# Attention with top-32 selection: two of three softmax divisions on VectorE instead of ScalarE, behind the 32nd best

**Trace summary.** One profiled execution on the slowest core, in us unless ns is written; L12 is line 12 of the kernel. 1 busy time (PEld: TensorE's weight loads), 2 busy tenths in 40 slices (PEclk: granted clock), 3 DMA queues, 4 the chain that ended last, 5 costly groups with the idle time before them and its releaser, 6 DMA issues.

```text
span 957.1 us, 18470 instructions
## 1 busy us (share of the span) xinstructions
PE 902.5 (94%) x5132; PEld 691.4 (72%) x5133; DVE 673.5 (70%) x2379; ACT 642.3 (67%) x1462; POOL 656.1 (69%) x639
## 2 busy tenths in 40 slices
PE   5598999999999999999999999999999999999997
PEld 2254857668595776858677685957785998998996
DVE  6898899889898898978988888987612621251211
ACT  3698889789887889879897898877723322242221
POOL 7999998978987899878889789874562312222221
PEclk9999999999999999999999999999999999999999
DMA  7621212221121222122122212201043061106110
GB/s 245 211 58 46 59 43 70 96 71 52 58 59 42 69 59 69 44 61 65 43 61 56 64 49 68 59 26 35 26 138 110 13 222 65 44 33 231 54 55 33
DMA packets 69275, 70.88 MB, mean 74 GB/s; under 512 B 15456, under 2 KB 50560, under 8 KB 69184
## 3 DMA queue, kind: packets, MB, share of 16 engines
q1 hardware_dynamic: 65264, 59.44, 20.4%
q0 software_dynamic: 3920, 10.40, 3.4%
HBM read 59.05 MB, written 10.76 MB: 73 GB/s over the span
## 4 chain that ended last, share of the span: by engine, by line
PE 76%; ACT 11%; POOL 6%; issue 4%; DMA 1%; SPq 0%; DVE 0%; POOLq 0%; ACTq 0%
PE m_ps L1492 19%; PE m_ps L1574 11%; PE m_ps L1518 9%; PE s_ps L1557 7%; PE t_ps L1449 6%; PE m_ps L1506 6%; PE o_ps L1465 5%; PE s_ps L1432 3%; ACT probs L1004 3%; PE o_ps L1557 3%; POOL scores L846 2%; ACT probsT L1038 2%; PE s_ps L1426 2%; ACT below L986 1%; PE t_ps L1426 1%
## 5 line engine op out<-in xcount | busy, mean ns | idle before, releaser
L846 POOL TENSOR_TENSOR scores<-scores,below 128x576 f32<-128x576 f32 x144 | 182.9, 1290 | 88.7 <-ACT below L986 88.6
L1213 DVE MAX8 top<-upper 128x8 f32<-128x288 f32 x572 | 227.2, 447 | 0.3 <-issue 0.3
L1492 PE MATMUL m_ps<-xT,w_sb 128*128 128x192 f32 x1152 | 203.0, 329 | 3.5 <-ACT xT L1045 2.9
L1492 PEld LDWEIGHTS m_ps<-xT,w_sb 128*128 128x128 f32 x1152 | 185.3, 190 | 10.1 <-ACT xT L1045 6.4
L1215 DVE MATCH_REPLACE8 upper<-top,upper 128x288 f32<-128x288 f32 x429 | 185.8, 444 | 0.2 <-issue 0.2
L1038 ACT COPY probsT<-t_ps 128x384 f32<-128x384 f32 x240 | 107.6, 501 | 34.6 <-PE t_ps L1449 34.6
L1449 PEld LDWEIGHTS t_ps<-ident,probs 128*128 128x128 f32 x720 | 85.7, 141 | 49.3 <-ACT probsT L1038 23.6
L1449 PE MATMUL t_ps<-ident,probs 128*128 128x128 f32 x720 | 104.3, 276 | 15.8 <-ACT probsT L1038 15.1
L994 ACT ACTIVATE probs<-scores,shift 128x576 f32<-128x576 f32 x144 | 112.1, 787 | 10.4 <-issue 6.3
L1213 DVE MAX8 top<-lower 128x8 f32<-128x288 f32 x286 | 111.0, 445 | 0.0
L986 ACT ACTIVATE below<-scores,steep_kth 128x576 bf16<-128x576 f32 x144 | 109.3, 777 | 2.2
(11 more groups left out here) (214 smaller groups left out, 1703.6 us busy)
## 6 DMA issues: line engine op xcount, KB each, us to landing
k_sb<-keys_t SPq DMA_DIRECT2D x48, 288.0 KB, 2.6
v_sb<-values SPq DMA_DIRECT2D x48, 256.0 KB, 2.7
raw<-e_w SPq DMA_DIRECT2D x12, 1024.0 KB, 5.2
maxout_rows<-x_rows SPq DMA_DIRECT2D x18, 256.0 KB, 2.2
q_sb<-queries_t SPq DMA_DIRECT2D x48, 64.0 KB, 2.5
w_sb<-w SPq DMA_DIRECT2D x2, 1536.0 KB, 8.6
q_rest<-queries_t SPq DMA_DIRECT2D x96, 16.0 KB, 2.3
v_sb<-values SPq DMA_DIRECT2D x48, 32.0 KB, 2.7
```

The costliest lines, as they stand in the source:

```text
L846: nc.gpsimd.tensor_tensor(scores[:, r % RING, i, :], scores[:, r % RING, i, :], below[:, i, :], ALU.subtract).then_inc(masked_ready, 1)
L1213: nc.vector.max(best, src).then_inc(topk_step, 1)
L1492: ins = nc.tensor.matmul(dst[:, a * BLK:(a + 1) * BLK], w_sb[:, w, c, (first + a) * P:(first + a + 1) * P], xT[:, m % 2, c, b % SPAN * BLK ...
```

**Timings so far.**

- median of 3 runs: 958.43 us (957.02 to 960.77)
- time of the profiled execution: 958.72 us
- its span: 957.1 us
- busy in the span: PE, DVE, ACT, POOL: 902.5, 673.5, 642.3, 656.1 us

**Reference program.**

```python
scores = scale * np.matmul(q, k.transpose(0, 1, 3, 2))            # (4, 8, 576, 576)
kth = np.partition(scores, -top_k, axis=-1)[..., -top_k:-top_k + 1]   # top_k = 32
scores = np.where(scores >= kth, scores, -1000000000.0)
scores = scores - np.max(scores, axis=-1, keepdims=True)
attn = np.exp(scores)
attn = attn / (np.sum(attn, axis=-1, keepdims=True) + 1e-09)
x = np.matmul(attn, v)                                            # then tokens x (heads * 64)
h = np.maximum(np.maximum(x @ w1, x @ w2), x @ w3)
x = h @ w_out
# then: 8 experts, the best one for each token, relu(x @ w1[e]) @ w2[e], weighted by its gate
```

**Modification.** The divisions of the second and third tile of each round (all but the last round) move from ScalarE (`nc.scalar.mul`) to VectorE (`tensor_scalar` by the inverse). VectorE now does sum, inverse and these two divisions in one place, after the 32nd best of the following round; before, sum and inverse stood in the midst of the search chain (from the fourth round on). GpSimd still divides the first tile, now behind `fold_rest`. TensorE waits for both semaphores as before, with its counts rewritten.

```diff
--- before.py
+++ after.py
@@ -57,14 +57,13 @@
 REST_TILE = 2
 FOLD_BUFS = 3
 FOLD_OPS = 3
+GPSIMD_TILES = 1
 KEYS_OF_BATCH = PPB
 
 THIS_ROUND = {"scalars": 8, "under0": 8, "under1": 9}
-NEXT_ROUND = {"under2": 2, "exp0": 2, "exp1": 4, "exp2": 4, "divide1": 8, "divide2": 8}
+NEXT_ROUND = {"under2": 2, "exp0": 2, "exp1": 4, "exp2": 4}
 RECTIFY_AT = 8
-STEPS = ("scalars", "under0", "under1", "under2", "exp0", "exp1", "exp2", "divide1", "divide2")
-INVERSE_AT = 5
-LATE_SUMS = 2
+STEPS = ("scalars", "under0", "under1", "under2", "exp0", "exp1", "exp2")
 DIFFERENCES = (1, 1, 0, 0, 1, 1, 2, 2)
 TOP_BUFS = 3
 
@@ -849,7 +848,7 @@
             def divide(r):
 
                 pool.wait_ge(inverses_ready, r + 1)
-                for i in range(GROUP if r == ROUNDS - 1 else 1):
+                for i in range(GROUP if r == ROUNDS - 1 else GPSIMD_TILES):
                     part = probs[:, r % PROB_BUFS, i, 0:SEQ]
                     nc.gpsimd.tensor_scalar(part, part, inverse[:, r % 2, i:i + 1], 0.0, ALU.mult, ALU.add)\
                       .then_inc(probs_ready, 1)
@@ -889,10 +888,10 @@
                     key_differences(r + AHEAD + 1)
                 if in_range(r + AHEAD):
                     fold_pair(r + AHEAD)
+                if in_range(r + AHEAD):
+                    fold_rest(r + AHEAD)
                 if in_range(r - 1):
                     divide(r - 1)
-                if in_range(r + AHEAD):
-                    fold_rest(r + AHEAD)
                 if r < 1:
                     for n in range(sum(DIFFERENCES[:r + AHEAD]), sum(DIFFERENCES[:r + AHEAD + 1])):
                         weight_difference(n)
@@ -995,16 +994,7 @@
                                          bias=shift[:, top_slot, i:i + 1], scale=SCALE,
                                          accum_out=sums[:, slot, i, 0:1]).then_inc(exps_done, 1)
 
-                def divide(i):
-                    if r == ROUNDS - 1:
-                        return
-                    if i == 1:
-                        act.wait_ge(inverses_ready, r + 1)
-                    part = probs[:, r % PROB_BUFS, i, 0:SEQ]
-                    nc.scalar.mul(part, part, inverse[:, slot, i:i + 1]).then_inc(probs_divided, 1)
-
-                return [scalars] + [lambda i=i, f=f: f(i) for f in (under, exp) for i in range(GROUP)] \
-                    + [lambda i=i: divide(i) for i in range(1, GROUP)]
+                return [scalars] + [lambda i=i, f=f: f(i) for f in (under, exp) for i in range(GROUP)]
 
             def copy_scores(r, i):
 
@@ -1202,6 +1192,14 @@
                 dve.wait_ge(sum_step, r + 1)
                 nc.vector.reciprocal(inverse[:, r % 2, :], full_sum[:, r % 2, :]).then_inc(inverses_ready, 1)
 
+            def divide(r):
+
+                dve.wait_ge(inverses_ready, r + 1)
+                for i in range(GPSIMD_TILES, GROUP):
+                    part = probs[:, r % PROB_BUFS, i, 0:SEQ]
+                    nc.vector.tensor_scalar(part, part, inverse[:, r % 2, i:i + 1], None, ALU.mult)\
+                      .then_inc(probs_divided, 1)
+
             def one_round(r):
                 slot, steps = r % FOLD_BUFS, [searched(r)]
 
@@ -1242,16 +1240,12 @@
                             wait_fold(i, 1 if k == 0 else FOLD_OPS)
                         part = upper[:, slot, i, :]
                         upper_at[i] = select(k, part, part, best_eight(r, i, k // 2), upper_at[i])
-                        if k == INVERSE_AT + 1 and i == 0 and r > LATE_SUMS:
-                            inverses(r - 1)
                     for i in range(tiles if k < SMALL_CHAIN else 0):
                         if k == 0:
 
                             wait_fold(i, 2)
                         part = lower[:, slot, i, :]
                         lower_at[i] = select(k, part, part, best_eight_lower(r, i, k // 2), lower_at[i])
-                    if k == INVERSE_AT and r > LATE_SUMS:
-                        full_sums(r - 1)
 
                 wait_apart(dve, passed, topk_step, steps[0])
                 pairs = top[:, r % TOP_BUFS, :, 0:TOP_STEP * (TOPK // 2 + 1)]
@@ -1259,9 +1253,10 @@
                                         AX.X, ALU.min).then_inc(pair_step, 1)
                 dve.wait_ge(pair_step, r + 1)
                 nc.vector.tensor_reduce(kth[:, r % TOP_BUFS, :], smaller[:, :, :], AX.X, ALU.max).then_inc(kth_ready, 1)
-                if 1 <= r <= LATE_SUMS:
+                if r >= 1:
                     full_sums(r - 1)
                     inverses(r - 1)
+                    divide(r - 1)
 
             dve.wait_ge(top_pads_ready, 2)
             dve.wait_ge(sum_pads_ready, 1)
@@ -1438,8 +1433,11 @@
                 if n == 0:
                     pe.wait_ge(ident_ready, 2)
                 if c == 0:
-                    pe.wait_ge(probs_ready, r + 1 if r < ROUNDS - 1 else ROUNDS + GROUP - 1)
-                    wait_apart(pe, passed, probs_divided, min(r + 1, ROUNDS - 1) * (GROUP - 1))
+                    early_rounds = min(r + 1, ROUNDS - 1)
+                    divided = early_rounds * GPSIMD_TILES + (GROUP if r == ROUNDS - 1 else 0)
+                    if divided > 0:
+                        wait_apart(pe, passed, probs_ready, divided)
+                    pe.wait_ge(probs_divided, early_rounds * (GROUP - GPSIMD_TILES))
 
                     wait_apart(pe, passed, scores_copied, scored(min(r + LAG + AHEAD, ROUNDS - 1), 1))
                 if n > 1:
```

**Predicted.** The prediction took TensorE to bound the middle of attention. Its terms, -7 us of TensorE's waits, -1 in the last rounds and +2 at the start, summed to -6, about 952.5 us, between 945 and 961.

**Outcome.** Run time went up by 2.0%.

The kernel after took 978.71 us (median of 4 runs, 973.15 to 983.96) against 959.5 us before: the ratio is 1.0203, with a 95% interval of 1.0123 to 1.0283. It is slower. The profiled execution took 983.96 us and its span is 982.4 us.

What follows compares the result with a forecast made beforehand.

Steps and rivals of the forecast that it cites:

- TensorE bounds the middle, and a shorter ScalarE returns its waits: Middle of attention: TensorE is busiest, so a faster ScalarE returns at most TensorE's 14.0 us of waits; about half, -7 us.
- 1 us at the end: Last rounds of attention, where the same ScalarE chain is exposed: -1 us.
- The places of sum, inverse and division cost nothing: Rounds of attention, forecast for the run of new places alone: no cost, within 0.5% of before, 954 to 964 us.
- Two divisions on VectorE cost 0.8 to 1.5 us a round: Each round on VectorE: a division takes 400 ns (lower guess) to 743 ns (upper bound), 0.8 to 1.5 us per round.
- The wait mostly goes, and pays for the divisions; the search stays at TensorE's pace: Between 100 and 650 us: VectorE's 57.3 us wait for exponentials mostly goes, covering its divisions; search keeps TensorE's pace.
- +2 us at the start: First 100 us, some seven rounds: VectorE's added load could cost 5 to 10 us, counted as +2 us.
- The way to the other side: TensorE's short rounds and the start: divisions take the full 1.5 us, VectorE becomes pacer, 965 us; slower given 0.15.

Runs made afterwards that it cites:

- the repeat: The kernel after, unchanged, run again for a second profile: 974.36 us (972.55 to 975.91, 4 runs), ratio 1.0155.

**Why the kernel became slower and the prediction missed.**

The prediction was 952.5 us, faster, in a range of 945 to 961; the kernel took 978.71 us. The main cause is that the two divisions fill VectorE's rounds, and that on VectorE they and GpSimd's instructions hold each other up. Of the 25.3 us between the two profiled spans 20.8 arise early, between the first and the ninth round: 15.9 in one step, where a single division took 15.49 us in place of 0.5, and 4.9 in the seven rounds behind it. The 38 rounds behind those add only 2.2 us, but there the whole relief of ScalarE, some 13 us, is used up.

Two kernels take the parts apart. With a search instruction (MAX8) of the same width in place of the two divisions, which GpSimd does not disturb, the kernel took 962.9 us, and with MAX8 over 8 columns there 945.25 us; so filling VectorE's rounds to that level costs 17.6 us. The real divisions add 11.5 us to that when the first takes 5.23 us (974.36 us), and some 10 more when it takes 15.49 (984 us). The load is in part the collision too: a division takes VectorE 507 ns with GpSimd idle and mostly 1001 to 1010 ns behind GpSimd's. What two undisturbed divisions a round would cost was not measured.

**TensorE bounds the middle, and a shorter ScalarE returns its waits: right in direction, but the size was off.** The prediction took half of TensorE's 14.0 us of waits, and 1 us at the end. With ScalarE freed of 47 x 2 divisions of 785 ns and VectorE given MAX8 over 8 columns in their place the kernel took 945.25 us against 959.56, a gain of about 14 us. Of that the waits booked on TensorE explain 6.0 us, as they fell from 14.0 to 8.0; the rest stands in no row of waits, but the same 100 us in the middle held 606 matmuls in place of 580. So the gain is not bounded by the booked waits, as the prediction took it to be.

**The places of sum, inverse and division cost nothing: right.** With them alone the kernel took 958.51 us, ratio 0.9991.

**Two divisions on VectorE cost 0.8 to 1.5 us a round: nearly right in size.** The single instruction needs 507 ns with GpSimd idle, 519 to 521 where it begins just ahead of GpSimd's division, and mostly 1001 to 1010 where it begins behind it. Mostly a round has one of each kind, 1.44 us together; the mean of the 46 pairs behind the first is 1.54 us, just past the upper bound. The Trainium skill, page "SBUF — State Buffer", section "Who interferes with whom", says that `tensor_scalar` on VectorE can run in a mode that takes the pair of SBUF ports shared with GpSimd, and that whoever issues first gets the pair for the whole instruction. The trace agrees on who is held up: GpSimd's division, which begins 0.07 us behind VectorE's first, goes from 753 to 1067 ns, and VectorE's second, which begins behind GpSimd's, takes 1008 ns. That VectorE ran in that mode is inferred from this. It also agrees that MAX8, which has one input, is spared: 741 to 762 ns every time. On how long the other side waits, the measurement decides: the loser waited 15.49 us, through a dozen GpSimd instructions of 0.7 to 1.8 us each, not through one.

**"The wait mostly goes, and pays for the divisions; the search stays at TensorE's pace": this step failed.** VectorE waited 57.3 us for the exponentials between 100 and 650 us, and the prediction took that wait to go by the new place of sum and inverse, and spent it as an account. The place alone left 51.3 us of it; with ScalarE relieved as well and next to no work on VectorE 30.9 us were left; only the divisions' own load took the rest. And the prediction never compared VectorE's new sum with the length of a round. In the kernel after a round of VectorE is, from one timeline, 11.8 us of search, 0.4 for the 32nd best, 0.4 for sum and inverse and 1.4 to 1.7 for the divisions: 14.0 us at the least. TensorE's rounds were 12.4 to 16.4 us, 13.97 on average from round 2 on. A floor at the average does not leave the average in place: the long rounds give back nothing and the short ones are cut off. With MAX8 over 8 columns in place of the divisions the rounds from 10 to 47 averaged 13.75 us; after the change 14.11, as before it (14.09). These 0.36 us times 37 are 13 us, the whole of ScalarE's relief. One line says it at a glance: a wait of 57.3 us of VectorE became a wait of 76.0 us of ScalarE for `kth`.

**"+2 us at the start": this step failed by far; it measured 20.8 us.** Rounds 2 to 9 had 12.4 to 14.8 us with full engines, and became 14.0 to 14.8: +4.9 us from round 2 to 9. With the new places alone these seven rounds took 90.7 us, so the divisions cost 8.9 there. The prediction had 5 to 10 us for this and cut it to 2, because GpSimd paces too and ScalarE's chain gets shorter; neither gave anything back. The step from round 1 to 2 grew by 5.9 us in one execution and by 15.9 in another, for one instruction. At 39.17 us GpSimd was in a stretch of some 15 us without a gap, and VectorE's division got no turn until it paused. When the first eight rounds keep their divisions on ScalarE the kernel takes 963.03 us, 15.7 us less: so much of the loss sits there, load and stall together. That it is GpSimd's work that the division waited for, and not the first use of the instruction, is shown by MAX8 in the same place (762 ns in that round) and by the first division on VectorE at 144.3 us, which took 1011 ns when the early rounds kept theirs on ScalarE. One enforced pause of 0.94 us on GpSimd gave 973.24 us in four short executions, but its division of 5.23 us was no shorter than in the repeat without the pause, so it adds little.

**The way to the other side was named, and priced too low.** The prediction put the slower case at 965 us, by load alone. That is close to what the load alone measured, 962.9 us with the undisturbed MAX8. The prediction knew nothing of the two engines holding each other up, and the profile before could not show it, as it had no such instruction on VectorE in these rounds.

What stays open: why the first division slipped through at 44.2 us in one profiled execution and not in the other. There GpSimd passes from `fold_rest` to its own division, behind a wait already fulfilled, so a short gap may or may not appear; the traces show none either way.

**What to carry to other kernels.**

Before moving work to an engine, add it to that engine's busy time per round and hold the sum against the shortest rounds, not the mean: idle time that stands in long rounds is not to be spent in short ones. A wait in a row says what ended it, not that a new place ends it; try the place alone. Before giving VectorE a `tensor_scalar` from SBUF to SBUF, look at GpSimd's timeline at that point: if it works without a gap, the instruction may wait as long as the stretch lasts, and GpSimd pays as well. To learn what a shift is worth, run the place with next to no work in it: here it showed a gain of 13 us that the move gave away.

**What the runs showed of the hardware.**

- A `tensor_scalar` of 128x576 float32, SBUF to SBUF, on VectorE took 506 and 507 ns with GpSimd idle, 519 to 521 where it began just ahead of GpSimd's division of the same size, mostly 1001 to 1010 where it began behind that, and 5.23 and 15.49 us in the midst of GpSimd's unbroken work. The three long ones ended at 44.11, 44.22 and 54.66 us, each 0.31 or 0.32 us behind the end of a GpSimd instruction.
- GpSimd's division of that size, a `tensor_scalar` too, took 753 ns beside VectorE's search instructions and 1067 ns when VectorE's began 0.07 us ahead of it.
- MAX8 over 128x576 beside the same GpSimd work takes 741 to 762 ns with no exception in 94. The form that is slower alone (742 against 507 ns) is the cheaper one beside a busy GpSimd: a pair took 1.42 us against 1.44 to 2.19, and a round 13.99 us against 14.13.
- While VectorE stalled, TensorE stood idle for 6.8 us, the granted clock was 0.79 between 50 and 75 us, and six transposes that take 0.82 us at the full 2.4 GHz (a granted clock of 1.00, in the kernel before) took 1.51 us. From 55 to 61 us, the first six microseconds of its work after the pause, the granted clock was 0.50, the level of 1.2 GHz; from 61 to 66 us it was 0.97.
